# The experts' second layer as seven half-width products in token passes 2 and 3

### What does this kernel compute?

```python
def _moe2_ref(x, w_gate, w1, w2) -> np.ndarray:
    N, D = x.shape
    E = w_gate.shape[1]
    logits = x @ w_gate
    logits = logits - logits.max()
    P = np.exp(logits)
    for _ in range(8):
        P /= P.sum(1, keepdims=True) + 1e-09
        P /= P.sum(0, keepdims=True) + 1e-09
        P *= N / E
    out = np.zeros((N, D), dtype=np.float32)
    for e in range(E):
        h = np.maximum(x @ w1[e], 0.0)
        ye = h @ w2[e]
        out += P[:, e:e + 1] * ye
    return out.astype(np.float32)
def reference(**kwargs):
    ...
    attn_out = _attn_ref(**attn_kwargs)
    B, H, S, D = attn_out.shape
    x = np.ascontiguousarray(attn_out.transpose(0, 2, 1, 3)).reshape(B * S, H * D)
    x = _moe_ref(x=x, **moe_kwargs)
    return _moe2_ref(x=x, **moe2_kwargs)
```

### Which lines change?

In passes 2 and 3 the second layer is done by Strassen's scheme too. Tokens and output features are halved: three pairs of token tiles, for each seven products of 256 columns. Four of the seven weight operands are differences; they are made once, in pass 1, by VectorE, split with the four plain blocks and written to device memory, of which seven blocks are kept. The hidden operands need four combinations per unit, made by GpSimd, which also makes the low parts that VectorE made. The second layer of the third pair runs between the first-layer products of the next unit. VectorE adds each bank to one of three running results, and only at the end of a pass is one of them added to two others. In pass 1 the second layer is computed as before, from the four plain blocks. The first kept weights of pass 2 are asked for ahead of pass 1's last stores.

```diff
-    kept2 = nc.dram_tensor("kept2", [UNITS, P, 2 * 2 * DM], fp32, kind="Internal").ap()
+    kept2 = nc.dram_tensor("kept2", [UNITS, P, 2, OPS * UX], fp32, kind="Internal").ap()
...
-                sp.dma_start(fw[r][:, :, :],
+                sp.dma_start(fw[r][:, 0:4, :].rearrange("p (c h) d -> p c (h d)", c=2),
...
+            first_again(1, 0, 0)
...
-                for c in range(2):
-                    for h in range(2):
-                        at = slice(h * 2 * P, (h + 1) * 2 * P)
-                        last = pool.tensor_tensor(fl[r][:, c, at], fw[r][:, c, at], f(fh[r][:, c, at]), ALU.subtract)
-                last.then_inc(f_split, 1)
+                for a in range(OPS + 1):
+                    last = pool.tensor_tensor(fl[r][:, a, :], fw[r][:, a, :], f(fh[r][:, a, :]), ALU.subtract)
+                    if a == W21:
+                        last.then_inc(f_split, 1)
+                last.then_inc(f_kept, 1)
...
+            def fold_sums(p, e, s):
+
+                V = fold_number(p, e, s)
+                r11, r22, r21, r12 = (raw[:, i, :] for i in range(4))
+
+                def combine(a, x, y, op):
+                    pool.tensor_tensor(g_raw(s, a), x, y, op).then_inc(sums_done, 1)
+
+                def low(a, x):
+                    return pool.tensor_tensor(g_block(s, 1, a), x, f(g_block(s, 0, a)), ALU.subtract)
+
+                wait_alone(pool, raw_done, V * 4 + 1)
+                low(G11, r11)
+                wait_alone(pool, raw_done, V * 4 + 2)
+                low(G22, r22)
+                wait_alone(pool, raw_done, V * 4 + 3)
+                combine(G3, r11, r21, ALU.subtract)
+                combine(G1, r21, r22, ALU.add)
+                wait_alone(pool, sums_done, V * 4 + 2)
+                combine(G2, g_raw(s, G1), r11, ALU.subtract)
+                wait_alone(pool, sums_done, V * 4 + 3)
+                wait_alone(pool, raw_done, V * 4 + 4)
+                combine(G4, r12, g_raw(s, G2), ALU.subtract)
+                low(G12, r12).then_inc(raw_free, 1)
+                wait_alone(pool, s_hi, V * 2 + 1)
+                for a in (G3, G1, G2):
+                    low(a, g_raw(s, a))
+                wait_alone(pool, s_hi, V * 2 + 2)
+                low(G4, g_raw(s, G4)).then_inc(s_split, 1)
...
+            def folded_product(k, t, unit):
+
+                F, s = fold_number(*unit), unit[2]
+                (at4, atu), (at53, at2) = halves(u_ps[t % 2]), halves(v_ps[t % 2])
+                if k == 0 and t == 0:
+                    wait_alone(pe, f_back[s % 2], fetched(*unit) * 16 + 16)
+                    wait_alone(pe, s_split, F + 1)
+                if k == 0 and t < 2:
+                    if isinstance(F, int) and F == 0:
+                        pe.wait_ge(z_free, UNITS * TH)
+                    else:
+                        wait_alone(pe, q_read, F * 15 - 15 + after_read(4, 2 - t))
+                if k == 0 and t == 2:
+                    wait_alone(pe, q_read, F * 15 + after_read(4, 0))
+                if k == 3:
+                    wait_alone(pe, q_read, F * 15 + after_read(0, t))
+                if k == 5:
+                    wait_alone(pe, q_read, F * 15 + after_read(1, t))
+                if k == 6:
+                    wait_alone(pe, q_read, F * 15 + after_read(2, t))
+                ps = (atu, at2, at53, atu, at4, at53, atu)[k]
+                a, b = ((G11, W11), (G12, W21), (G1, V1), (G2, V2), (G22, V4), (G4, W22), (G3, V3))[k]
+                for part, w in ((0, fh), (0, fl), (1, fh)):
+                    done = pe.matmul(ps, g_block(s, part, a)[:, t * P:(t + 1) * P], w[s % 2][:, b, :],
+                                     start=(k < 2 and part == 0 and w is fh), stop=(part == 1), skip_group_check=(k > 1))
+                done.then_inc(q_done, 1)
+
+            def folded_step(p, e, s):
+
+                unit, last = (p, e, s), isinstance(e, int) and e == E - 1 and s == UE - 1
+                old = None if p == 1 and isinstance(e, int) and e == 0 and s == 0 else before(p, e, s)
+                V, opens, q = unit_number(p, e, s) + 1, last, p + 1 if last else p
+                more = not (last and p == PASSES - 1)
+                if more:
+                    hidden_opens(p, e, s + 1)
+                for k in range(4):
+                    if more:
+                        hidden_part(k, V, s + 1, q, opens)
+                    if old:
+                        for n in ((0, 1, 2), (3, 4), (5, 6), ())[k]:
+                            folded_product(n, 2, old)
+                if more:
+                    for k in range(4, OPS):
+                        hidden_part(k, V, s + 1, q, opens)
+                for some in ((0, 1, 2), (3, 4), (5, 6)):
+                    for t in range(2):
+                        for n in some:
+                            folded_product(n, t, unit)
...
-            def second_hi(V, s, pairs):
-
-                wait_alone(act, f_in[s % 2], pairs * 16 + 16)
+            def second_hi(V, s):
+
+                wait_alone(act, t_chain, V * 4 + 4)
                 copy(fh[s % 2][:, :, :], fw[s % 2][:, :, :]).then_inc(f_hi, 1)
...
+            def folded_hi(new, unit=None, turn=None):
+
+                p, e, s = new
+                V, F = unit_number(*new), fold_number(*new)
+
+                def operands(*ks):
+                    if turn is not None:
+                        for k in ks:
+                            operands_hi(turn, xt[turn], k)
+
+                def hi(ps, a):
+                    act.activation(g_block(s, 0, a), ps, ACT.Relu).then_inc(gh_done, 1)
+
+                def keep(ps, i):
+                    act.activation(raw[:, i, :], ps, ACT.Relu).then_inc(raw_done, 1)
+
+                act.wait_ge(p_done, V * OPS + 1)
+                act.wait_ge(u2_out, V)
+                copy(p1[:, :], at1).then_inc(p1_out, 1)
+                operands(0)
+                if unit:
+                    sums_hi(unit)
+                operands(1, 2)
+                act.wait_ge(c22_out, V + 1)
+                if isinstance(F, int) and F == 1:
+                    act.wait_ge(z_done, UNITS * TH)
+                elif not (isinstance(F, int) and F == 0):
+                    wait_alone(act, q_done, F * (3 * OPS) - 3 * OPS)
+                hi(at6, G11)
+                if not (isinstance(F, int) and F == 0):
+                    wait_alone(act, raw_free, F)
+                keep(at6, 0)
+                act.wait_ge(p_done, V * OPS + 5)
+                hi(at1, G22)
+                keep(at1, 1)
+                act.wait_ge(c21_out, V + 1)
+                keep(at7, 2)
+                act.wait_ge(c12_out, V + 1)
+                hi(at5, G12)
+                keep(at5, 3)
+                operands(3, 4, 5, 6)
...
+            def sums_hi(unit):
+
+                F, s = fold_number(*unit), unit[2]
+                wait_alone(act, sums_done, F * 4 + 3)
+                if s % 2:
+                    copy(gs[:, 0, G3:G2 + 1, :], gsw[:, G3:G2 + 1, :]).then_inc(s_hi, 1)
+                else:
+                    copy(accr[:, 1, 0:3 * NH], x_all[:, 3, 0:3 * NH]).then_inc(s_hi, 1)
+                wait_alone(act, sums_done, F * 4 + 4)
+                copy(g_block(s, 0, G4), g_raw(s, G4)).then_inc(s_hi, 1)
...
+                    second_hi(V + 1, s + 1)
...
+            def second_sums(V, s, pairs):
+
+                raw2 = fw[s % 2]
+                wait_alone(dve, f_in[s % 2], pairs * 16 + 16)
+                for n, o, a, b in ((0, V1, W12, W11), (1, V3, W22, W12), (1, V2, W22, V1), (3, V4, W21, V2)):
+                    if n:
+                        wait_alone(dve, t_chain, V * 4 + n)
+                    dve.tensor_tensor(raw2[:, o, :], raw2[:, a, :], raw2[:, b, :], ALU.subtract).then_inc(t_chain, 1)
...
+            def read(i, t, unit):
+
+                p, e, s = unit
+                F = fold_number(*unit)
+                rest, half = z_rest[p][:, t, :], z_half[p][:, t, :]
+                u, v = u_ps[t % 2], v_ps[t % 2]
+                z, ps, tile = ((half[:, UX:DM], u[:, UX:2 * UX], p * TH + TH // 2 + t),
+                               (rest[:, 0:UX], v[:, 0:UX], p * TH + t),
+                               (half[:, 0:UX], u[:, UX:2 * UX], p * TH + TH // 2 + t),
+                               (half, v[:, :], p * TH + TH // 2 + t),
+                               (rest[:, UX:3 * UX], u[:, :], p * TH + t))[i]
+                weight = gate[:, tile, bass.ds(e, 1)]
+                wait_alone(dve, q_done, F * (3 * OPS) + after_product((0, 2, 4, 5, 6)[i], t))
+                if i == 3:
+                    wait_alone(dve, q_read, F * 15 + after_read(2, t))
+                if isinstance(e, int) and e == 0 and s == 0 and i != 3:
+                    dve.tensor_scalar(z, ps, weight, None, ALU.mult).then_inc(q_read, 1)
+                else:
+                    dve.scalar_tensor_tensor(out=z, in0=ps, scalar=weight, in1=z,
```

(180 more changed lines are left out.)

245 lines of the change are left out of this document (140 added, 105 removed).

### What did one profiled run look like?

The page is one execution under the profiler, slowest core; times in us unless marked ns, Lnnn a source line. Parts: engine busy times, 40 slices in busy tenths (PEclk is TensorE's granted clock), DMA queues, the critical chain, the costliest instruction groups (busy, mean ns, idle before and its releaser), DMA issues.

```text
span 2040.9 us, 34208 instructions
## 1 busy us (share of the span) xinstructions
PE 2019.8 (99%) x11800; PEld 1857.6 (91%) x11800; DVE 1290.1 (63%) x2700; ACT 629.9 (31%) x1443; POOL 626.8 (31%) x923
## 2 busy tenths in 40 slices
PE   8999999999999999999979999999999999999999
PEld 6999999999988999899879999999989998998998
DVE  8877768756586556555645655655666565565565
ACT  7665656545333233233311111111121111111111
POOL 5545545565576666768520000000000000000000
PEclk9999999999999999999989999999999999999999
DMA  5544534223566676766664555555456555545452
GB/s 152 134 108 123 129 101 123 78 74 88 185 249 248 261 251 246 270 239 257 222 250 178 196 181 189 179 196 186 173 202 209 187 184 191 190 174 200 176 186 109
DMA packets 119709, 371.13 MB, mean 182 GB/s; under 512 B 27968, under 2 KB 61248, under 8 KB 95040
## 3 DMA queue, kind: packets, MB, share of 16 engines
q1 hardware_dynamic: 119328, 369.64, 52.6%
q10 hardware_dynamic: 288, 0.30, 0.0%
HBM read 272.91 MB, written 96.99 MB: 181 GB/s over the span
## 4 chain that ended last, share of the span: by engine, by line
PE 96%; DVE 2%; ACT 1%; DMA 0%; issue 0%; POOL 0%; SPq 0%; ACTq 0%; DVEq 0%; POOLq 0%
PE bank L1015 38%; PE bank L955 34%; PE bank L888 10%; PE bank L895 10%; PE bank L879 1%; PE bank L841 1%; PE bank L853 1%; DMA ehl<-kept 0%; DVE prob L1359 0%; PE bank L861 0%; PE bank L811 0%; PE bank L837 0%; ACT prob L1097 0%; POOL fhl L773 0%; PE bank L1035 0%
## 5 line engine op out<-in xcount | busy, mean ns | idle before, releaser
L955 PE MATMUL bank<-xh,ehl 128*128 128x384 f32 x2688 | 702.2, 336 | 10.8 <-DMA ehl<-kept 10.8
L1015 PE MATMUL bank<-fhl,gh 128*128 128x512 f32 x2304 | 712.1, 390 | 0.4 <-DVE z_sb L1523 0.4
L1532 DVE SCALAR_TENSOR_TENSOR z_sb<-bank,gate,z_sb 128x512 f32<-128x512 f32 x540 | 404.5, 749 | 254.2 <-PE bank L1015 254.2
L1015 PEld LDWEIGHTS bank<-fhl,gh 128*128 128x128 f32 x2304 | 430.5, 188 | 86.3 <-DVE z_sb L1523 0.6
L955 PEld LDWEIGHTS bank<-xh,ehl 128*128 128x128 f32 x2688 | 488.7, 188 | 15.3 <-issue 11.7
L955 PE MATMUL bank<-xl,ehl 128*128 128x384 f32 x1344 | 450.6, 335 | 0.0
L1015 PE MATMUL bank<-fhl,gl 128*128 128x512 f32 x1152 | 450.1, 391 | 0.0
L1081 ACT ACTIVATE p<-bank 128x384 f32<-128x384 f32 x96 | 47.2, 492 | 743.8 <-PE bank L955 743.8
L1015 PEld LDWEIGHTS bank<-fhl,gl 128*128 128x128 f32 x1152 | 216.2, 188 | 45.3
L955 PEld LDWEIGHTS bank<-xl,ehl 128*128 128x128 f32 x1344 | 253.1, 188 | 3.6
L1484 DVE SCALAR_TENSOR_TENSOR gl<-bank,gh 128x384 fp32r<-128x384 f32 x384 | 204.2, 553 | 62.3 <-ACT gh L1215 51.3
(11 more groups left out here) (122 smaller groups left out, 2195.7 us busy)
## 6 DMA issues: line engine op xcount, KB each, us to landing
ehl<-kept SPq DMA_DIRECT2D x64, 1792.0 KB, 7.3
fhl<-kept SPq DMA_DIRECT2D x64, 1024.0 KB, 4.8
kept<-ehl SPq DMA_DIRECT2D x32, 1792.0 KB, 6.7
kept<-fhl SPq DMA_DIRECT2D x32, 1024.0 KB, 6.1
stage<-in_moe_w_in_dram SPq DMA_DIRECT2D x64, 256.0 KB, 2.9
stage<-in_moe_w_out_dram SPq DMA_DIRECT2D x64, 256.0 KB, 2.7
fw<-in_moe_w_dram SPq DMA_DIRECT2D x32, 512.0 KB, 4.3
ew<-in_moe_w_dram SPq DMA_DIRECT2D x32, 256.0 KB, 2.8
```

Source lines behind the costliest of these rows:

```text
L955: done = pe.matmul(ps, w[r][:, a, kc, :], x[:, b, kc, :], start=(first and kc == 0 and w is eh and x is xh), stop=(kc == 1 and w is el), s ...
L1015: done = pe.matmul(z_ps[t % 3][:, :], x[:, c, at], w[r][:, c, :], start=(c == 0 and x is ghf and w is fh), stop=(c == 1 and x is glf))
L1532: dve.scalar_tensor_tensor(out=z, in0=ps, scalar=weight, in1=z, op0=ALU.mult, op1=ALU.add).then_inc(z_free, 1)
```

### What were the times without the change?

| what | value |
|---|---|
| median of 3 runs | 2045.03 us (2042.49 to 2045.41) |
| the profiled execution | 2042.6 us, its span 2040.9 us |
| TensorE (PE) busy | 2019.8 us, 99% |
| VectorE (DVE) busy | 1290.1 us, 63% |
| ScalarE (ACT) busy | 629.9 us, 31% |
| GpSimd (POOL) busy | 626.8 us, 31%, none of it after about 1130 us |
| DMA | 371.13 MB, 182 GB/s |
| mean granted TensorE clock | 0.996 |
| a pass-1 unit: ScalarE's 1024-column conversion began at 799.46 and at 814.96 us | 15.50 us |
| TensorE's idle time before the first layer's matmuls, ended by the load of kept weights | 10.8 us |
| ScalarE, eviction 128x384 to the hidden values | 492 ns |
| VectorE, 128x384 low part of hidden values; sum with the accumulator | 553 ns; 558 to 567 ns |
| VectorE, 128x288 product of SBUF operands | 542 ns |
| VectorE, 128x512 weighing and adding of a tile | 749 ns |
| GpSimd, 128x192 and 128x256 subtraction | 594 ns and 739 ns |

### What did the forecast say?

The prediction took TensorE to bound the experts before, and a closed loop of one unit to bound pass 1 after. 2045 + 94 - 53 - 9 = 2077 us, 8 times in 10 between 2045 and 2105.

### What happened to the run time?

The edit cost 3.8% of the run time.

| what | before | after |
|---|---|---|
| median | 2043.76 us (4 runs, 2042.07 to 2045.41) | 2122.47 us (4 runs, 2120.72 to 2122.98) |
| ratio to before, 95% interval | 1 | 1.0384 (1.0366 to 1.0402) |
| span of the profiled execution | 2040.9 us | 2120.3 us |
| PE / DVE / ACT / POOL busy | 99 / 63 / 31 / 31% | 95 / 70 / 39 / 67% |
| ScalarE's copies of the first product, unit 0 to unit 31 | 482.8 us | 594.3 us |

The last four rows are a balance of the whole change. The copy of a unit's first product happens once per unit, so its start times mark the units: pass 1 lost 111.5 us, the turn gained 15.8, passes 2 and 3 gained 27.9, the end lost 11.2. With 0.4 us at the start that is the 79.4 us between the spans.

What follows compares the result with a forecast made beforehand.

Steps and rivals of the forecast that it cites:

- VectorE's four differences: Pass 1: VectorE's four weight combinations, about 2.1 us per unit, must precede ScalarE's conversion, so they count in the loop.
- Pass 1 pays, by a closed loop of one unit: Pass 1: waits through VectorE, ScalarE and GpSimd take 18.7 us per unit; TensorE waits 3.2, 94 us over 29 units.
- The evictions: Pass 1: ScalarE's evictions of the next hidden unit with their VectorE steps, about 3.9 us of the loop.
- 63 matmuls of 256 columns save 0.8 us per unit, 53 us in all: Passes 2 and 3, second layer: 7.4 us per unit at 117 ns spacing instead of 8.20; 64 units give back about 53.
- The other half of this step: Passes 2 and 3: VectorE's 10.6 us and GpSimd's 11.3 us per unit both fit and arrive in time.
- The wait of 10.8 us for the first kept weights goes, for 9 us: Start of pass 2: asking for its weights earlier removes most of the 10.8 us of waiting, 9 us.
- TensorE's busy share should fall in pass 1 alone: Whole kernel: TensorE's busy share drops only in pass 1, where it waits some 3.2 us per unit.

### Why was the prediction wrong?

**The main cause of the outcome.** The change is slower because of pass 1, where its weight preparation lengthened a closed loop of waits through ScalarE, GpSimd and VectorE from an estimated 12 us (by the lengths of the same links in the kernel before), hidden under 15.5 us of matmuls, to 19.15 us per unit. With that preparation left out the kernel took 2015.5 us instead of 2122.5, and pass 1 ran at 15.51 us per unit again. With all of the preparation kept, and only the order of the work altered on GpSimd, on VectorE and in SyncE's queue, it took 2042.5 us. Of the 107 us, 80 are thus order; 27 stayed even so, with GpSimd busy 85% of pass 1 and VectorE 81%, and VectorE's four differences taking 3.2 to 5.9 us in most units beside GpSimd instead of 1.9; how much of the 27 us this stretching explains, no run took apart. That the loop runs through VectorE's differences was shown by making them three bank reads later in the changed kernel, with nothing else altered: its period rose from 19.15 to 20.1 us and the kernel took 2151.7 us.

**Pass 1 pays, by a closed loop of one unit: right in mechanism, too small.** The prediction gave the loop 18.7 us and pass 1 a loss of 94 us; the trace has 19.15 us and 111.5 us. The term that was off was VectorE's four differences: reckoned at 2.1 us, they took 2.9, since GpSimd worked beside them for much of the time. The evictions were shorter than reckoned, 3.5 us against 3.9. The rest is the number of units: the loss was counted for 29, and all 31 intervals together lost 3.6 us each.

**63 matmuls of 256 columns save 0.8 us per unit, 53 us in all: the step that failed by most.** The spacing of the matmuls was nearly right, 119 ns against 117. But a unit shrank by 0.55 us and not 0.83: about 0.7 us in the second layer itself (7.5 us instead of 8.2); TensorE then gives back 0.06 us in the first layer, whose matmuls now alternate with shorter ones (7.36 us for 42 instead of 7.30), and somewhat under 0.1 us of waiting. From the fourth unit of pass 2 to the last unit of pass 3 the gain was 27.9 us. In it is a loss of 5.4 us at the second turn (from pass 2 to pass 3), which the prediction did not have: VectorE made the low parts of the next pass's operands ahead of two bank reads.

```profile
1614.90 1.82 DVE L1626 TENSOR_TENSOR xl<-xt,xh 128x768 fp32r<-128x768 f32 x2
...
1618.37 0.96 DVE L1626 TENSOR_TENSOR xl<-acc,xh 128x768 fp32r<-128x768 f32 x1
1619.24 0.48 DVE L1803 SCALAR_TENSOR_TENSOR z_half<-bank,gate,z_half 128x256 f32<-128x256 f32 x1
```

In this timeline of the changed kernel five such instructions hold VectorE from 1614.90 to 1619.3 us, and TensorE, which needs the bank that the last line reads, started no matmul for 4.0 us. After that stall its granted clock was the lower of its two levels, 1.2 GHz, for some 3 us, which is most of the rest of the 5.4. In the kernel before, no unit at this turn took longer than 15.51 us. The other half of this step was right: in passes 2 and 3 GpSimd was busy for 11.3 us of a unit and VectorE for 11.0, where 11.3 and 10.6 had been forecast, and TensorE hardly waited for either.

**The end of the kernel: left out of the sum.** From the last unit's first copy to the end it took 37.0 us instead of 25.8. In passes 2 and 3 the third of the three pairs of token tiles is always done one unit late, between the products of the next unit. Behind the last units there are no such products, and TensorE waits for the bank reads, as this piece of the chain of waits of the changed kernel shows (start us, us, what):

```profile
2092.26 4.68 PE bank L1146 x39
2097.14 0.21 DVE z_rest L1803
2097.35 0.45 issue
2097.80 0.74 DVE z_half L1803
...
2099.74 0.97 PE bank L1146 x6
```

Here 39 matmuls are followed by 2.8 us in which VectorE's reads stand in the chain, before six more can go. Of the 11.2 us, some 2.5 are work moved there, namely the third pair of an earlier unit, and 1.4 are the last sums of the running results (line 1811), which stand in the chain too.

**The wait of 10.8 us for the first kept weights goes, for 9 us: right, and too small.** The stretch of three units around the turn into pass 2 gained 15.8 us, and TensorE no longer waited for those weights at all. About 2.5 of them are the third pair put off by a unit, which come back at the end.

**"TensorE's busy share should fall in pass 1 alone": right**, apart from that end. It was busy for 503.3 of 510 us in pass 1 before and for 535.3 of 610 after. Its granted clock averaged 0.95 there instead of 1.00, as after several of its stalls it was granted the lower of its two levels, 1.2 GHz, for a while. The loop did not care: ScalarE's 1792-column conversion began at 798.17, 817.31 and 836.49 us. In the first of these two intervals the clock was at the lower level for some 3 us, in the second never, and they are 19.14 and 19.18 us.

Together: forecast 94 - 53 - 9 = 32 us. Measured 111.5 in pass 1, 15.8 back at the turn, 27.9 back later, 11.2 at the end, 79 us in all. Of the 47 us between the two, the gain of the narrower matmuls makes 25, pass 1 makes 17.5 and the end 11.2, while the turn takes back 6.8. The direction and its cause were right. The range was missed because a gain of 0.83 us was counted in all 64 units, the end and the second turn were put at nothing, and VectorE's differences in the loop were priced as if GpSimd stood idle beside them.

### What carries over to other kernels?

Before adding work to an engine with idle time, write down what its instructions wait for and whom they release, in program order, and follow the releases until they come back to the start: the sum of such a ring is a floor on the step, however low each engine's busy share is (here GpSimd 71%, VectorE 62%, ScalarE 32% of pass 1 after the change). Work that only a later pass needs belongs behind whatever the current pass waits for, on every engine that touches it and in the DMA queue too; moving it on one alone may close the next ring. And when work is put off to be hidden under the next unit, ask what hides it behind the last one.

### What did the runs show of the hardware?

- VectorE's differences of two SBUF operands depend on what GpSimd does. Four of 128x256 took 1.9 us with GpSimd idle, 2.9 us with GpSimd subtracting for part of the time, and 4.67 us with GpSimd subtracting nearly throughout. VectorE's 128x512 reads of a bank stayed at 0.73 to 0.76 us in all of them. Single instructions show that it is held up rather than slowed. With the order altered on GpSimd, on VectorE and in SyncE's queue, one difference took 7.76 us while GpSimd ran eleven instructions with no gap between them, and it ended 0.3 us after GpSimd's next pause had begun, one of 0.18 us:

```profile
975.96 7.76 DVE L1768 TENSOR_TENSOR fw<-fw 128x256 f32<-128x256 f32 x1
```

- In the other direction four GpSimd subtractions of 128x384, usually 3.94 us, took 7.19 us beside VectorE's 128x768 subtractions: the first alone took 4.3 us and ended 0.8 us after VectorE's last, and the other three took 1.0 us each. The Trainium skill, "SBUF — State Buffer", section "Who interferes with whom", says that a VectorE instruction with two SBUF inputs contends with a GpSimd instruction that reads SBUF, and that one with at most one, outside the modes that use both of VectorE's ports, does not; the traces agree on both.
- A 128x256 weighing and adding from a bank took VectorE 0.48 us, and one of 128x512 0.75 us: halving the columns saved only a third of the time, so more and narrower reads cost VectorE more.
- Loads of 128 to 256 KB landed after a median of 6.0 to 7.2 us where they were issued just behind a store of 1792 KB in the same queue, and after 2.6 to 3.0 us where they were issued ahead of it.
